# Attention bursts one step earlier in each tile, and SBUF tensors moved to multiples of 1024 bytes

### What is the reference?

```python
# attention: batch 8, heads 8, seq 576, head_dim 64, independent chunks of 64 tokens
scores = scale * np.matmul(q_c, k_c.transpose(0, 1, 2, 4, 3))
scores = scores - np.max(scores, axis=-1, keepdims=True)
attn = np.exp(scores)
attn = attn / (np.sum(attn, axis=-1, keepdims=True) + 1e-09)
out = np.matmul(attn, v_c)
# _moe_ref: 4608 tokens, d_model 512, d_ff 2048
h = x @ w_in
g = np.maximum(h, 0.0) + np.log1p(np.exp(-np.abs(h)))
return (g @ w_out).astype(np.float32)
# _moe2_ref: 4608 tokens, d_model 512, d_ff 768
h = np.maximum(np.maximum(x @ w1, x @ w2), x @ w3)
return (h @ w_out).astype(np.float32)
```

### What does the change do?

The bursts run at f = 2, 6, 10 and 14, and the turns move with them: the first turn of a tile's first quarter now runs in the last step of the tile before. The SBUF tensors are laid out anew: a filler of 896 bytes is put first, and the small tensors, 704 bytes together, move from before the phase tensors to a place among them.

```diff
-    BURST_AT = {3: 0, 7: 1, 11: 2, 15: 3}
-    TURN_AT = {0: (0, 0), 1: (0, 1), 4: (1, 0), 5: (1, 1), 8: (2, 0), 9: (2, 1), 12: (3, 0), 13: (3, 1)}
+    BURST_AT = {2: 0, 6: 1, 10: 2, 14: 3}
+    TURN_AT = {0: (0, 1), 3: (1, 0), 4: (1, 1), 7: (2, 0), 8: (2, 1), 11: (3, 0), 12: (3, 1)}
...
+        sb("to_slab", [P, TOK // 2 - 32])
         win_hi = sb("win_hi", [P, FB, TOK], F32R)
...
-        ident = sb("ident", [P, P])
-        row_max = sb("row_max", [P, 2, CH])
-        row_sum = sb("row_sum", [P, CH])
-        row_den = sb("row_den", [P, CH])
-        row_inv = sb("row_inv", [P, 2, CH])
...
         probs_t = sb("probs_t", [P, 2, CH // 2, D], into=ph1)
-        sb("unused", [P, 4, TOK], into=ph1)
+        ident = sb("ident", [P, P], into=ph1)
+        row_max = sb("row_max", [P, 2, CH], into=ph1)
+        row_sum = sb("row_sum", [P, CH], into=ph1)
+        row_den = sb("row_den", [P, CH], into=ph1)
+        row_inv = sb("row_inv", [P, 2, CH], into=ph1)
+        sb("fill", [P, 4 * TOK - P - 6 * CH], into=ph1)
...
                     if not last and f in TURN_AT:
                         turn(t + 1, *TURN_AT[f])
+                    if f == FB - 1 and ahead:
+                        turn(t + 2, 0, 0)
...
             normalise(1, 0, probs[:])
+            turn(1, 0, 0)
             tile(0, True, False, True)
```

### What did one profiled run look like?

How to read it: one execution, slowest core, us unless ns; L and a number is a source line. 1 busy time by engine, 2 the same in 40 slices (tenths; PEclk the granted TensorE clock), 3 DMA queues, 4 the chain that set the end, 5 groups by cost and what they waited for, 6 DMA issues and landing times.

```text
span 1498.1 us, 21379 instructions
## 1 busy us (share of the span) xinstructions
PE 1456.9 (97%) x8368; PEld 1176.9 (79%) x8368; DVE 873.4 (58%) x1442; ACT 520.6 (35%) x893; POOL 125.5 (8%) x118
## 2 busy tenths in 40 slices
PE   5899999999999999999999999999999999999999
PEld 4677887878878788787788778888888888888887
DVE  6888888888888888888887872121212122122211
ACT  3344445454454444445444341211112121211211
POOL 6641000000000000000001930000000000000000
PEclk9999999999999999999999999999999999999999
DMA  7331102012020111201101310101010110101000
GB/s 232 86 106 36 64 22 71 23 42 69 23 71 21 43 52 41 71 22 43 50 8 57 105 35 29 51 6 56 0 56 14 42 41 15 56 0 56 14 14 28
DMA packets 38078, 70.14 MB, mean 47 GB/s; under 512 B 4224, under 2 KB 4224, under 8 KB 38016
## 3 DMA queue, kind: packets, MB, share of 16 engines
q1 hardware_dynamic: 38016, 69.22, 14.4%
HBM read 51.38 MB, written 17.83 MB: 46 GB/s over the span
## 4 chain that ended last, share of the span: by engine, by line
PE 86%; DVE 9%; ACT 3%; issue 1%; DMA 1%; DVEq 0%; SPq 0%; ACTq 0%
PE pair L329 28%; PE pair L330 28%; PE pair L331 28%; DVE gsum L716 2%; DVE gsum L713 2%; PE pair L371 1%; DVE gsum L719 1%; PE pair L343 1%; DVE gsum L709 1%; DVE probs_t L664 1%; ACT g_hi L507 1%; ACT expo L529 1%; ACT expo L527 1%; DVE row_sum L641 1%; DMA k_sb<-k_dram 1%
## 5 line engine op out<-in xcount | busy, mean ns | idle before, releaser
L329 PE MATMUL pair<-x_hi,win_hi 128*128 128x512 f32 x1152 | 457.4, 397 | 21.2 <-DVE gsum L719 11.7
L330 PE MATMUL pair<-x_hi,win_lo 128*128 128x512 f32 x1152 | 452.1, 392 | 0.0
L331 PE MATMUL pair<-x_lo,win_hi 128*128 128x512 f32 x1152 | 451.2, 392 | 0.0
L329 PEld LDWEIGHTS pair<-x_hi,win_hi 128*128 128x128 f32 x1152 | 217.8, 189 | 76.7 <-DVE gsum L719 16.3
L331 PEld LDWEIGHTS pair<-x_lo,win_hi 128*128 128x128 f32 x1152 | 217.8, 189 | 47.0
L330 PEld LDWEIGHTS pair<-x_hi,win_lo 128*128 128x128 f32 x1152 | 217.9, 189 | 44.9
L329 PE MATMUL pair<-g_hi,wout_hi 128*128 128x512 f32 x576 | 227.3, 395 | 2.2 <-DVE g_lo L676 2.2
L507 ACT CAST g_hi<-gsum 128x512 fp32r<-128x512 f32 x144 | 89.3, 620 | 401.1 <-DVE gsum L719 379.4
L331 PE MATMUL pair<-g_lo,wout_hi 128*128 128x512 f32 x576 | 227.1, 394 | 0.0
L330 PE MATMUL pair<-g_hi,wout_lo 128*128 128x512 f32 x576 | 227.0, 394 | 0.0
L765 DVE TENSOR_TENSOR branch_max<-pair,first_branch 128x512 f32<-128x512 f32 x54 | 37.4, 692 | 298.3 <-PE pair L331 280.5
(11 more groups left out here) (73 smaller groups left out, 1342.6 us busy)
## 6 DMA issues: line engine op xcount, KB each, us to landing
q_sb<-q_dram SPq DMA_DIRECT2D x36, 256.0 KB, 3.3
k_sb<-k_dram SPq DMA_DIRECT2D x36, 256.0 KB, 3.8
v_sb<-v_dram SPq DMA_DIRECT2D x36, 256.0 KB, 2.9
out_dram<-stage SPq DMA_DIRECT2D x36, 256.0 KB, 2.0
y_scratch<-stage SPq DMA_DIRECT2D x32, 256.0 KB, 2.1
y_raw<-y_scratch SPq DMA_DIRECT2D x32, 256.0 KB, 3.3
raw<-w_out_dram SPq DMA_DIRECT2D x22, 256.0 KB, 2.9
raw<-w_max_dram SPq DMA_DIRECT2D x18, 256.0 KB, 2.6
```

Of the source, the lines that this page charges most:

```text
L329: pe.matmul(ps, w_hi, x_hi_, start=start, stop=False)
L330: pe.matmul(ps, w_lo, x_hi_, start=False, stop=False)
L331: return pe.matmul(ps, w_hi, x_lo_, start=False, stop=stop)
```

### What were the times without the change?

| | |
|---|---|
| median of 3 runs | 1499.1 us (1496.71 to 1499.33) |
| profiled execution | 1499.88 us, its span 1498.1 us |
| granted clock of TensorE | 0.994 |
| TensorE matmuls | 1456.9 us busy, 97% of the span |
| TensorE weight loads | 1176.9 us, 79%, beside the matmuls |
| VectorE, ScalarE, GpSimd | 58%, 35%, 8% |
| chain that ended last | PE 86%, DVE 9%, ACT 3% |
| matmuls with x moving | 3 lines of 1152 and 3 of 72 |
| matmuls with g or wx moving | 3 lines of 576 and 3 of 216 |

### Faster or slower?

Change in run time: -0.96%.

The changed kernel takes 1482.9 us (median of 4 runs, 1481.6 to 1484.35) against 1497.9 us before (4 runs): a ratio of 0.9904 with a 95% interval of 0.9886 to 0.9922. The profiled execution took 1484.04 us, with a span of 1482.1 us and a granted clock of 0.995. The same helper lines of TensorE are one number further down: L329 to L331 are now L330 to L332, and x_lo, L670 before, is L671.

A forecast was written before the change was run, and what follows sets the result against it. TensorE was taken to bound the kernel, its matmuls filling 97% of the span. 1499.1 - 15.7 (layout) - 9.4 (waits) = 1474.0 us, lowered to 1471 us for x perhaps gaining too; 8 times in 10 between 1422 and 1492 us.

The forecast's parts named there:

- the second term: Tile ends: earlier bursts, notably at f = 14, were to remove all 9.4 us of TensorE's 7 waits for x_lo.
- the first term: TensorE matmuls: the new layout was to speed up the 2376 products with g or wx moving, gaining 15.7 us.
- The matmuls gain 6.6 ns each.: TensorE: the 2376 products with g or wx moving were to drop from 233.3 to 226.7 ns between starts.
- The start address of the moving operand makes the 6.6 ns.: SBUF: slow moving operands stood 832 bytes past a multiple of 1024, fast ones 128; this address was blamed for 6.6 ns.
- x may gain as well, up to 81 us, one chance in four.: TensorE: 226.7 ns might fall toward 213.3 ns, 81 us over 6048 matmuls; a large part got one chance in four.
- The burst at f = 14 removes the 9.4 us of waits for x_lo.: Tile ends: moving VectorE's normalisation out of the last step was to save the whole 9.4 us.
- The turn that comes into the last step stands where VectorE has slack.: Last step: four transposes ahead of the softplus were to fit VectorE's slack, the removed shift about paying for them.
- The parts add up.: Whole kernel: both gains were subtracted in full, 1499.1 - 15.7 - 9.4 = 1474.0 us.
- The other side, 1503 us, by a softplus that the turn delays.: Layout gives nothing; turn at f = 15 delays softplus 1.8 us in each of 7 tiles: 1503 us; slower overall 0.05.

### Why was the prediction right in its direction and too large in its sum?

The prediction was a gain of 25 us in two terms, 15.7 us from faster matmuls by the new layout and 9.4 us from waits for x_lo at the tile ends. With 3 us more for the chance that matmuls with x gain too, it was 1471 us, with a range of 1422 to 1492 us. Measured were 1482.9 us, a gain of 15.0 us. The main cause of the gain is the layout: the 2376 matmuls with g or wx as the moving operand start every 226.7 ns in place of 233.3 ns. The earlier bursts keep that gain from being lost again at the tile ends, but nothing of the second term came: the waits for x_lo are 9.4 us before and after. That the 15.0 us agree with the 15.7 us of the first term alone is partly luck. The matmuls with x gained about 2.5 us that the sum of the two terms did not hold, and up to the first tile end, where a tile's worth of faster matmuls (1.5 us) should have told, only 0.2 us came of it (138.7 and 138.5 us).

- *The matmuls gain 6.6 ns each.* Right, in size too, for those with g or wx moving: with 226.7 ns measured, 2376 x 6.6 ns = 15.7 us. The end of the kernel shows it almost without a wait in the way: from the last making of x_lo in phase 1 on, phase 2 has 648 such matmuls and the last tile of phase 1 has 192, together 840 x 6.6 ns = 5.5 us, and that part became 5.7 us shorter.
- *The start address of the moving operand makes the 6.6 ns.* This step failed in its reason. With x and the first weights at 832 bytes past a multiple of 1024, the place blamed for the slowness, matmuls of x with these weights stayed at 389 ns, and those with wx moving, from 512, stayed slow at 394 ns (1498.04 us, no change). The trace of the kernel before speaks against it too: x against the weights in wx, 704 bytes further on modulo 1024, started every 228.8 ns, and the same x against win every 226.7 ns. What counts is how the operands stand to one another. Where all moving and stationary operands stood a multiple of 128 bytes apart (0 or 768), every group in phase 2 was at 389 ns; wherever some stood 64 bytes past such a multiple, some groups took up to 394 ns. A multiple of 1024 is not needed: 64 bytes more ahead of g and wx in the old layout gave the same time as the whole new layout under the old schedule (1491.91 and 1491.71 us).
- *x may gain as well, up to 81 us, one chance in four.* Below 226.7 ns it did not: in phase 2 x against win is at 226.7 ns before and after. What x gained is small: 216 matmuls against wx came down from 228.8 to 226.7 ns, and 1728 in phase 1 from 228.6 to 227.4 ns on average, about 2.5 us in all. The Trainium skill gives 215.7 ns from start to start for warm back-to-back matmuls of 512 columns (TensorE: Matmul & The Clock Gate, section "Wait — 56ns, not 53.3ns?"). No run here came below 226.7 ns in a long stretch, and the measurement decides.
- *The burst at f = 14 removes the 9.4 us of waits for x_lo.* This is the step of the sum that failed: the waits are 9.4 us after the change too. Two things were missed. First, the terms are not independent. TensorE with the faster matmuls reaches the tile end earlier while VectorE does not, and with the layout alone the waits rose to 14.8 us. The earlier bursts then take 5.4 us off, as they take 4.4 us off on the old layout (9.4 to 5.0 us). Second, the turn that came into the last step took back what was left, which is the next step.
- *The turn that comes into the last step stands where VectorE has slack.* Wrong. VectorE ran without a gap, and its softplus of the last step began at 512.86 us though its input was ready at 510.83 us. With the changed kernel's first turn moved back to the tile's own first step, the waits fell from 9.4 to 0.4 us and the time to 1472.98 us. That this is within 2 us of the figure predicted for the change itself is in part luck, since the 2.5 us of x and the stretches at half clock were not in its sum as such. The reading of the waits was right, and the placement of the turn spent what it offered.
- *The parts add up.* They do not: alone they gave 6.5 us (layout, 1491.71 us) and 4.3 us (bursts, 1494.21 us), together 15.0 us. The intervals leave this difference of 4.2 us uncertain by about as much, and the spans of the profiled executions put it at 3.1 us. With the layout alone, waits of 1.93 to 1.94 us at four tile ends were followed by a stretch at half the granted clock, where matmuls started 427 ns apart, at 1.6 us each, 6.4 us in all. With both parts these waits are 1.2 us, and from 160 us to the end of the matmuls there is no such stretch. Less one such stretch before 160 us, worth 1.6 to 1.7 us, in the kernel before and one in the changed kernel, which neither part alone has, this gives the 3.1 us. The Trainium skill says that a monitor of TensorE's recent activity gates the array's clock down to half (TensorE: Matmul & The Clock Gate, section "What's actually happening"); the trace agrees, with a granted clock of 0.52 over the 3.4 us that begin 0.5 us after the wait.
- *The other side, 1503 us, by a softplus that the turn delays.* The delay is there, 2.0 us in the last step, but it cost about the 1.2 us per tile end that the earlier burst had freed, and not more. The layout gave its gain besides. By the terms named for it, 1499.1 - 9.4 + 7 x 1.8 us, that case comes to 1502.3 us.

What stays open is why 64 bytes between operands cost time, and why by so different amounts: 2.3 ns of duration where x moves and 5 ns where g or wx moves. With x at 192 and the weights at 128 the first product of g took 395 ns at addresses at which it took 390 ns with x at 128. And x gained 1.2 ns in phase 1, though neither x nor its weights moved against each other. So the place of other tensors bears on a matmul too; which ones, no run here tells apart. Distances other than multiples of 64 bytes were not tried. It is open too why, with the layout alone, waits of 1.93 to 1.94 us were followed by the half clock, and waits of 3.02, 2.13 and 1.90 us were not.

### What carries over to other kernels?

Compare the start-to-start time of equal matmuls with different operands in stretches without waits. If they differ at the same clock, look at the start addresses, and put all moving and stationary operands at the same place modulo 128 bytes, which a filler of 64 bytes can do. A faster bottleneck engine can make its waits on another engine longer (those for x_lo went from 9.4 to 14.8 us with the layout alone), so price a speed-up stage by stage: the share that falls into a stage with a handover at its end may come back only when the other engine's work ahead of that handover is cut too. Work that is not needed for the next handover (here a turn) belongs behind it, in the step after it.

### What did the runs show of the hardware that was not expected?

- Equal 128x512 matmuls at full clock started every 226.7 ns or every 233.3 ns, by how their tensors stood to one another in SBUF. Shifting everything by 704 bytes changed neither number; shifting one group by 64 bytes removed the slow one.
- The same misplacement cost 2.1 to 2.3 ns from start to start where x moved, and 6.6 ns where g or wx moved.
- A wait of TensorE of 1.93 us in a stretch that was otherwise full was followed by matmuls 427 ns apart, and cost 1.6 us more than itself; waits of 1.3 us and less behind the first 160 us never were, and of the longer ones not all.
